# Token stage of a fused mixer kernel: x split two tiles ahead, a third PSUM bank for the channel products, results written over their residuals

**Trace summary.** The page is one execution under the profiler, slowest core; times in us unless marked ns, Lnnn a source line. Parts: engine busy times, 40 slices in busy tenths (PEclk is TensorE's granted clock), DMA queues, the critical chain, the costliest instruction groups (busy, mean ns, idle before and its releaser), DMA issues.

```text
span 652.3 us, 15313 instructions
## 1 busy us (share of the span) xinstructions
PE 637.2 (98%) x6254; PEld 611.8 (94%) x6254; DVE 343.9 (53%) x561; ACT 280.4 (43%) x572; POOL 256.2 (39%) x262
## 2 busy tenths in 40 slices
PE   9899999999999999999999999999999999999998
PEld 5778999999999999999999999998899999999997
DVE  7958774255564255564132277559655655463112
ACT  5755544234544234544233464547453544442000
POOL 6757852133323133323111747337534424432110
PEclk9999999999999999999999999999999999999999
DMA  9485212016103006101013415052514143320202
GB/s 320 141 322 196 94 47 85 2 32 234 48 3 129 2 32 234 48 3 38 1 37 105 151 61 169 25 146 49 131 39 123 41 105 73 82 71 19 73 0 73
DMA packets 47444, 58.50 MB, mean 90 GB/s; under 512 B 16784, under 2 KB 40848, under 8 KB 47376
## 3 DMA queue, kind: packets, MB, share of 16 engines
q1 hardware_dynamic: 47376, 57.54, 27.9%
HBM read 44.55 MB, written 9.44 MB: 83 GB/s over the span
## 4 chain that ended last, share of the span: by engine, by line
PE 91%; DVE 4%; issue 1%; ACT 1%; POOL 1%; DMA 1%; DVEq 0%; ACTq 0%
PE banks L782 24%; PE banks L812 23%; PE banks L1229 22%; PE banks L1114 5%; PE banks L1293 4%; PE banks L412 3%; PE banks L473 2%; PE banks L533 2%; PE banks L541 2%; PE banks L1621 1%; PE banks L727 1%; DVE whole L1160 1%; DMA stage<-w 1%; DVE cos_t L1166 1%; DVE tail L361 1%
## 5 line engine op out<-in xcount | busy, mean ns | idle before, releaser
L796 DVE SCALAR_TENSOR_TENSOR hidL<-banks,hidH 128x384 fp32r<-128x384 f32 x96 | 53.3, 555 | 104.5 <-ACT hidH L792 104.3
L782 PE MATMUL banks<-uH,w1H 128*128 128x384 f32 x288 | 100.5, 349 | 0.3 <-POOL w2L L238 0.3
L812 PE MATMUL banks<-hidH,w2H 128*128 128x384 f32 x288 | 96.8, 336 | 1.0 <-DVE u_t L754 0.5
L782 PE MATMUL banks<-uH,w1L 128*128 128x384 f32 x288 | 96.7, 336 | 0.0
L782 PE MATMUL banks<-uL,w1H 128*128 128x384 f32 x288 | 96.7, 336 | 0.0
L812 PE MATMUL banks<-hidH,w2L 128*128 128x384 f32 x288 | 96.6, 335 | 0.0
L812 PE MATMUL banks<-hidL,w2H 128*128 128x384 f32 x288 | 96.3, 334 | 0.0
L792 ACT ACTIVATE hidH<-banks 128x384 fp32r<-128x384 f32 x96 | 47.1, 490 | 77.6 <-PE banks L782 77.6
L398 POOL TENSOR_TENSOR k_end<-qka_sb,tail 112x384 f32<-112x384 f32 x32 | 30.7, 960 | 69.0 <-DVE tail L361 69.0
L782 PEld LDWEIGHTS banks<-uH,w1H 128*128 128x128 f32 x288 | 54.2, 188 | 2.5 <-POOL w2L L238 0.6
L812 PEld LDWEIGHTS banks<-hidH,w2H 128*128 128x128 f32 x288 | 54.1, 188 | 2.4 <-issue 1.7
(11 more groups left out here) (152 smaller groups left out, 1586.0 us busy)
## 6 DMA issues: line engine op xcount, KB each, us to landing
qka_sb<-qka SPq DMA_DIRECT2D x28, 582.5 KB, 6.5
v_sb<-v_nat SPq DMA_DIRECT2D x32, 144.0 KB, 6.0
stage<-w SPq DMA_DIRECT2D x6, 768.0 KB, 5.1
x_dram<-u_t SPq DMA_DIRECT2D x8, 576.0 KB, 3.5
x_f<-x_dram SPq DMA_DIRECT2D x24, 192.0 KB, 2.9
stage<-x_dram SPq DMA_DIRECT2D x8, 576.0 KB, 4.3
out_t<-stage SPq DMA_DIRECT2D x24, 192.0 KB, 1.9
stage<-tok_r_t SPq DMA_DIRECT2D x3, 768.0 KB, 4.4
```

Of the source, the lines that this page charges most:

```text
L782: last = nc.tensor.matmul(ps[:, 0:HALF], w[:, f, P * k:P * (k + 1)], x[half][:, k, :], start=(k == 0 and i == 0), stop=(k == DM_TILES - 1 ...
L796: nc.vector.scalar_tensor_tensor(hidL[s % 2][:], hid_ps[s % 2][:, 0:HALF], 0.0, hidH[s % 2][:].bitcast(F32), ALU.max, ALU.subtract).then_i ...
L812: last = nc.tensor.matmul(acc[m][:, 0:HALF], w[:, f, P * m:P * (m + 1)], x[s % 2][:], start=(f == 0 and i == 0), stop=(f == F_TILES - 1 an ...
```

**Timings so far.**

| what | before |
|---|---|
| median of 3 runs | 654.39 us (653.74 to 654.66) |
| profiled execution, its own time | 654.03 us |
| its span | 652.3 us |
| TensorE matmuls busy | 637.2 us (98%) |
| VectorE busy | 343.9 us (53%) |
| ScalarE busy | 280.4 us (43%) |
| GpSimd busy | 256.2 us (39%) |
| mean granted TensorE clock | 0.999 of full speed |

**Computes.**

```python
def _moe2_ref(x, w_theta, w_tok_r, w_tok_i, w_ch):      # x: 4 x 768 x 384
    theta = x @ w_theta                                  # 384 x 384
    zr, zi = x * np.cos(theta), x * np.sin(theta)
    y = np.einsum('ts,bsd->btd', w_tok_r, zr) + np.einsum('ts,bsd->btd', w_tok_i, zi)   # 768 x 768
    u = x + y
    return u + np.maximum(u @ w_ch, 0.0)                 # 384 x 384
```

**Modification.**

`act_split_x` and `pool_split_x` in step j now work on the tile two ahead instead of one, and stand behind the u2 operations instead of ahead of them; one more split of each kind stands before the stage. `act_planes` still works on the tile one ahead, but behind the u2 operation and the split. The channel products use three PSUM banks instead of two, and TensorE waits for the result three tiles back, not two. `dve_final` writes over the residual in `x_res` instead of into one of two output buffers, the store reads from there, and the load of the next residual waits for the three stores.

```diff
-        th_ps, ch_ps = [bank[0], bank[1]], [bank[6], bank[7]]
+        th_ps, ch_ps = [bank[0], bank[1]], [bank[6], bank[7], bank[3]]
...
-        out_sb = [stage[i][:, 0:HALF] for i in range(2)]
...
         def load_res(sp, b, half):
             if b:
-                sp.wait_ge(S["fin_done"], 2 * DM_TILES * (b - 1) + DM_TILES * (half + 1) + START)
+                sp.wait_ge(S[f"out_done{half}"], 16 * DM_TILES * b + START)
...
                 G = 2 * DM_TILES * b + t
-                if G > 1:
-                    pe.wait_ge(S["fin_done"], G - 1 + START)
+                if G >= DM_TILES:
+                    pe.wait_ge(S["fin_done"], G - DM_TILES + 1 + START)
...
-                        last = nc.tensor.matmul(ch_ps[t % 2][:, 0:HALF], w[:, k, P * m:P * (m + 1)],
+                        last = nc.tensor.matmul(ch_ps[m][:, 0:HALF], w[:, k, P * m:P * (m + 1)],
...
                 dve.wait_ge(S["c_ready"], 2 * DM_TILES * b + t + 1 + START)
-                wait(dve, S[f"out_done{t % 2}"], 16 * (DM_TILES * b + t // 2) + START)
-                nc.vector.scalar_tensor_tensor(out_sb[t % 2], ch_ps[t % 2][:, 0:HALF], 0.0, x_res[half][:, m, :],
+                nc.vector.scalar_tensor_tensor(x_res[half][:, m, :], ch_ps[m][:, 0:HALF], 0.0, x_res[half][:, m, :],
                                                ALU.max, ALU.add).then_inc(S["fin_done"], 1)
...
-                sp.dma_start(out_t[b, P * m:P * (m + 1), HALF * half:HALF * (half + 1)], out_sb[t % 2]
-                             ).then_inc(S[f"out_done{t % 2}"], 16)
+                sp.dma_start(out_t[b, P * m:P * (m + 1), HALF * half:HALF * (half + 1)], x_res[half][:, m, :]
+                             ).then_inc(S[f"out_done{half}"], 16)
...
         def token_act(act):
             for b in range(BATCH):
                 for j in range(TOK_TILES):
-                    if b + 1 < BATCH and after(b + 1, j)[0] < BATCH:
-                        act_split_x(act, *after(b + 1, j))
-                        act_planes(act, *after(b + 1, j))
                     if b or j:
                         act_u2(act, *before(b, j))
+                    if TOK_TILES * (b + 1) + j + 2 < TOK_TILES * BATCH:
+                        act_split_x(act, *after(*after(b + 1, j)))
+                    if TOK_TILES * (b + 1) + j + 1 < TOK_TILES * BATCH:
+                        act_planes(act, *after(b + 1, j))
...
         def token_pool(pool):
             for b in range(BATCH):
                 for j in range(TOK_TILES):
-                    if b + 1 < BATCH and after(b + 1, j)[0] < BATCH:
-                        pool_split_x(pool, *after(b + 1, j))
                     if b or j:
                         pool_u2(pool, *before(b, j))
+                    if TOK_TILES * (b + 1) + j + 2 < TOK_TILES * BATCH:
+                        pool_split_x(pool, *after(*after(b + 1, j)))
...
             pool_split_x(pool, 1, 0)
+            pool_split_x(pool, 1, 1)
...
             act_split_x(act, 1, 0)
+            act_split_x(act, 1, 1)
             act_planes(act, 1, 0)
```

**Outcome.** The edit saved 1.1% of the run time.

| | before | after |
|---|---|---|
| median | 654.37 us (653.74 to 654.66, 4 runs) | 646.62 us (646.54 to 647.49, 4 runs) |
| ratio, 95% interval | | 0.9886 (0.9869 to 0.9903) |
| profiled execution, its own time | 654.03 us | 646.60 us |
| its span | 652.3 us | 644.9 us |
| TensorE matmuls busy | 637.2 us (98%) | 635.4 us (99%) |

The change gains 7.75 us, 1.1%. TensorE has the same 6254 matmuls, and VectorE, ScalarE and GpSimd run as many instructions as before.

The account below looks back on a forecast made before the run. TensorE was taken to bound the token stage, so only its waits could be gained: 654.4 - 5.0 (bank) - 1.2 (split), about 648.2 us, range 646.6 to 650.4.

Parts of the forecast that it names:

- The bank: Channel products: a third bank removes the third tile's wait for VectorE to empty the first's bank; 5.0 us gained.
- The split: Theta products: splitting two tiles ahead makes x's low part before z's; 1.4 us of waits, perhaps 1.2 stays gained.
- The results in place: VectorE's 6.2 us of waits for stores go, but this gives nothing more.
- The way to the other side: Later plane copies delay transposed x and theta: 0.5 us in 18 steps, 9 us, ending at 657 us; slower 0.03.

**Why the prediction was right, and what it got by luck.**

**The cause.** The kernel got 7.75 us faster, 654.37 to 646.62 us, because TensorE, which bounds the token stage, lost its last waits there: five in the channel products, worth 5.3 us, and two in the theta products, worth 2.0 us. In the trace 5.26 us are gone from the channel stretches, 1.97 us from the first four theta steps, and 0.2 us lie ahead of these, within scatter. With the third PSUM bank alone the kernel took 648.69 us, 5.45 us gained; with bank and earlier split but not the results in place it took 646.51 us, the same as the whole.

**The bank.** I said that the third channel tile waits because the five angle operations stand ahead of VectorE's first finishing operation, and priced it at 5.0 us from stretches of 8.12 and 7.07 us where 36 matmuls need 6.28. Right in mechanism and nearly in size (5.26 us in the trace). Putting the finishing operations ahead of the angle, with two banks, gained 5.27 us, and one bank for all three tiles cost 26.3 us. Pricing by the length of the stretch and not by the listed idle time (3.9 us) was needed: behind each wait the next nine matmuls took 1.83 us in place of 1.57, so each of the five restarts costs 0.26 us that the list of waits doesn't have.

**The split.** I said that GpSimd makes the low part of x behind those of z, and took 1.4 us of waits, of which 1.2 would stay gained. The mechanism is right: with only GpSimd's split put back behind z, the kernel took 648.33 us. The size was short, 1.97 us in the trace: I had left out the restarts here, which I had counted for the bank, and taken off 0.2 us for no measured reason. This is the mis-sized term, 0.8 of the 1.6 us between the 648.2 us forecast and the 646.6 measured. The bank's term was 0.3 us short, and the rest is the 0.2 us ahead of the stage and the difference between the spans of two executions (7.4 us) and the medians (7.75 us).

**The range.** It ran from 646.6 to 650.4 us, and the median of 646.62 us lies at its very edge; two of the four executions took 646.54 and 646.60. That the range held is luck.

**The sum.** I added the two terms as if they were independent. They are not. With the split alone the kernel took 652.37 us against 654.14, and its gain did not come from theta: the time to the end of the first channel stretch was 32.68 us against 32.10 before, since VectorE is slower than TensorE in the short first steps, and the wait there grew from 1.6 to 2.7 us, behind which TensorE's granted clock was 0.50. Its gain came from later channel waits that became shorter (6.64 against 7.07 us a stretch), because in GpSimd's new order one VectorE operation met less of GpSimd's subtraction (0.39 against 0.95 us). With the bank in place the split's gain stays (from the first theta to the last six channel tiles 199.78 us with the bank alone, 197.79 with both), since the bank removes the wait at which they would have been lost. So the sum holds for the two together, and nothing in the prediction had asked whether it would.

**The results in place.** I said they give nothing. Right: alone 654.23 against 654.14 us, and VectorE shows no wait for a late residual in the kernel after.

**The way to the other side.** I feared that the copy of the 16-bit planes, now later, would delay the transposed x, at 9 us. It didn't happen. As I had said, the planes are used a whole step later: the transposed tile had some 6 us to spare (issue at 500.30, first read at 509.42, landing after a median of 2.8 us). But the danger was real in another place: with the copy put last in ScalarE's step, behind the sines, the kernel took 651.08 us, through the load of x that is issued behind it into one of three buffers; with a fourth buffer it took 647.00 us.

**What to carry to other kernels.**

Where a chain of waits is nearly all one engine, price each wait by the length of its whole stretch against the same work without a wait, and then ask what stands at the next wait: a gain ahead of it stays only if the other engine isn't late there too. Before adding a buffer, look at what the releasing engine does ahead of the release; moving that was worth as much here as a PSUM bank. And two operations that don't depend on each other can still be tied by the order of a queue behind one of them and by the number of buffers that its loads use.

**What the runs showed of the hardware that was not expected.**

- A wait of TensorE of 2.7 us was followed by 3.3 us at a granted clock of 0.50 to 0.53, and nine matmuls took 3.25 us where they take 1.57; the mean clock shows it in six of eight executions. Behind 1.6 us the clock stayed at 1.00. With matmuls in place of the idle time it stayed at 1.00 too.
- The VectorE operation that makes `whole` (128x384 float32, in SBUF), begun while a GpSimd subtraction was under way, ended behind it: with one input 0.21 to 0.25 us behind the subtraction's end (0.36 us alone, up to 1.21 us so), with two inputs 0.40 to 0.45 us behind it (0.56 us alone, up to 1.16 us so). One that began ahead of the subtraction was not slowed: 0.36 us, begun at 436.46 with the subtraction at 436.54, in the kernel with the split alone.
- A plain float32 matmul of 128x384 on TensorE (an identity, and a repeated view of it) took 0.645 us, and one of the kernel's on rounded operands 0.174 us.
